# Attention, MLP and soft mixture of experts: weight halves, slot scaling and output rearranged, with extra TensorE products

### What does this kernel compute?

```python
attn = softmax(mask(q @ k.T / 8)); x = attn @ v              # x: 2304 x 512
h = x @ w_in                                                 # 512 x 2048
g = where(h >= 1, h, where(h <= -1, 0, (h + 1) ** 2 / 4))
y = g @ w_out                                                # 2048 x 512
logits = y @ phi                                             # 2304 x 32 (8 experts x 4 slots)
d = exp(logits - logits.max(0)); d /= d.sum(0) + 1e-9        # over tokens
slot_in = (d.T @ y).reshape(8, 4, 512)
slot_out[e] = maximum(slot_in[e] @ w1[e], 0) @ w2[e]         # w1: 512 x 1024, w2: 1024 x 512
c = exp(logits - logits.max(1)); c /= c.sum(1) + 1e-9        # over slots
out = c @ slot_out
```

### What does the change do?

GpSimd makes the low halves of steps 0 to 3 at ticks 4 to 7 (before: 2, 4, 6, 8). The logits of a unit are copied by VectorE before, not after, the total; the transposes take all 128 rows. The division by the total moves from the slot sums into the selection matrix. TensorE gets 19 products into bank 7, which nobody reads, between the parts of the last side chain. The last two w1 tiles come in halves as the last MLP steps free their place. Output uses 18 buffers, and every fourth tile goes out on ScalarE's queue.

```diff
-        slot_in = place("slot_in", [ROWS, DM], F32, YT_AT + 2048)
...
-        o_sb = [place(f"o_sb{i}", [P, DM], F32, c_at + 2048 * i) for i in range(NO)]
+        o_sb = [place(f"o_sb{i}", [P, DM], F32, tile_at[8] + 2048 * i) for i in range(NT - 2)]
+        o_sb += [place(f"o_sb{i}", [P, DM], F32, c_at + 2048 * (i + 2 - NT)) for i in range(NT - 2, NT)]
...
+        pool_split_at = {PRO_PHASES + f: f for f in range(POOL_SPLITS)}
...
+        out_on_act = lambda k: k % 4 == 0
...
+            def load_half(f):
+
+                n, half = divmod(f - STREAM[-N_RING], 2)
+                w = DC * EF // 2
+                sp.wait_ge(s_y, Y_USED(FF * last + f))
+                sp.dma_start(w1_sb[6 + n][:].rearrange("p c n -> p (c n)")[:, w * half:w * half + w],
+                             w1[6 + n].rearrange("(p c) n -> p (c n)", p=P)[:, w * half:w * half + w]
+                             ).then_inc(s_e[6 + n], 16)
...
+                if t - second_tick(FF * last) in [2 * f for f in STREAM[-N_RING:-1]]:
+                    load_half((t - second_tick(FF * last)) // 2)
...
-            for n in (6, 7):
-                load_expert(n)
             load_rest(9)
+            load_half(STREAM[-1])
             load_expert(EXPERTS + 2, 1)
...
             for k in range(NT):
+                if out_on_act(k):
+                    continue
                 if k % 2 == 0:
                     sp.wait_ge(s_oa, k // 2 + 1)
                 else:
                     sp.wait_ge(s_ov, k // 2 + 1)
-                for r0, rows, to in OUT_ROWS[k]:
-                    sp.dma_start(out[to:to + rows, :], o_sb[k % NO][r0:r0 + rows, :]).then_inc(s_out[k % NO], 16)
-            for i in range(NO):
-                sp.wait_ge(s_out[i], OUT_DONE(i + NO * ((NT - 1 - i) // NO)))
+                for here, there in rows_of(k):
+                    sp.dma_start(out[there, :], o_sb[k][here, :]).then_inc(s_out, 16)
+            sp.wait_ge(s_out, OUT_COUNT)
...
                 pe.wait_ge(s_lg, u + 1)
+                pe.wait_ge(s_d, u + 1)
...
-                    mm = pe.transpose(bank[:, b, 64 * j:64 * j + 64], exp_all[0:64, P * j:P * j + P],
-                                      ident[0:64, 0:64])
+                    mm = pe.transpose(bank[:, b, P * j:P * j + P], exp_all[:, P * j:P * j + P], ident[:])
...
+            def keep_busy(n):
+
+                for _ in range(n):
+                    pe.matmul(bank[:, 7, 0:U], g_hi[:, 0, 0:P], g_hi[:, 0, :], start=True, stop=True)
+
             for j in range(NJ):
                 side_turn_y(last, j)
+            pe.wait_ge(s_ga, MLP_STEPS)
+            keep_busy(3)
             side_partial(last)
+            keep_busy(2)
             side_logits(last)
+            keep_busy(9)
             side_turn_d(last)
+            keep_busy(1)
             side_slots(last)
+            keep_busy(4)
 
             pe.wait_ge(s_slotin, 1)
+            pe.wait_ge(s_acc, UNITS)
             pe.wait_ge(s_diag, DIAG_PICK)
             for c in range(DC):
-                mm = pe.matmul(bank[:, 6, SLOTS * c:SLOTS * c + SLOTS], slot_in[:, c:DM:DC], sel_sum[0:ROWS, 0, :],
+                mm = pe.matmul(bank[:, 6, SLOTS * c:SLOTS * c + SLOTS], slot_acc[:, c:DM:DC], sel_tot[0:ROWS, :],
                                start=True, stop=True)
...
             for k in range(0, TOKENS // P, 2):
                 act.wait_ge(s_o, k + 1)
-                if k >= NO:
-                    act.wait_ge(s_out[k % NO], OUT_DONE(k - NO))
-                act.activation(o_sb[k % NO][:], bank[:, k % 4, :], ACT.Copy).then_inc(s_oa, 1)
+                act.activation(o_sb[k][:], bank[:, k % 4, :], ACT.Copy).then_inc(s_oa, 1)
+                if out_on_act(k):
+                    act.wait_ge(s_oa, k // 2 + 1)
+                    for here, there in rows_of(k):
+                        act.dma_start(out[there, :], o_sb[k][here, :]).then_inc(s_out, 16)
...
                 dve.tensor_scalar(col(c_neg), col(new), -1.0, None, ALU.mult).then_inc(s_lmax, 1)
+                if u:
+                    dve.wait_ge(s_dturn, u)
+                dve.tensor_copy(exp_all[ROWS:P, :], bank[ROWS:P, bank_of["sum", u], 0:U]).then_inc(s_lg, 1)
...
-                dve.tensor_copy(exp_all[SLOTS:2 * SLOTS, :],
-                                bank[SLOTS:2 * SLOTS, bank_of["sum", u], 0:U]).then_inc(s_lg, 1)
...
+            dve.wait_ge(s_tot, UNITS + 2)
+            dve.wait_ge(s_diag, DIAG_PICK)
+            dve.tensor_scalar(sel_tot[0:ROWS, :], sel_sum[0:ROWS, 0, :], small[0:ROWS, c_tot:c_tot + 1], None,
+                              ALU.mult).then_inc(s_slotin, 1)
             side_slots(last)
-
-            dve.wait_ge(s_tot, UNITS + 2)
-            dve.wait_ge(s_acc, UNITS)
-            dve.tensor_scalar(slot_in[:], slot_acc[:], small[0:ROWS, c_tot:c_tot + 1], None,
-                              ALU.mult).then_inc(s_slotin, 1)
...
-                if k >= NO:
-                    dve.wait_ge(s_out[k % NO], OUT_DONE(k - NO))
-                dve.tensor_copy(o_sb[k % NO][:], bank[:, k % 4, :]).then_inc(s_ov, 1)
+                dve.tensor_copy(o_sb[k][:], bank[:, k % 4, :]).then_inc(s_ov, 1)
...
-                if t in split_w_at and split_w_at[t] < POOL_SPLITS:
-                    split_w_lo(split_w_at[t])
+                if t in pool_split_at:
+                    split_w_lo(pool_split_at[t])
```

More of the change, by code:

```diff
@@ L70, in build @@
         small = place("small", [P, 16])
+        sel_tot = place("sel_tot", [P, SLOTS])
         own = place("own", [P, 2, 2, MAX_NB])
@@ L156, in build @@
         c_t = place("c_t", [P, TOKENS], F32R, c_at + 12288)
-        NO = 6
         ht_sb = [place(f"ht_sb{g}", [P, EFC, P], F32, c_at + 21504 + 4096 * g) for g in range(2)]
-        o_sb = [place(f"o_sb{i}", [P, DM], F32, c_at + 2048 * i) for i in range(NO)]
+        o_sb = [place(f"o_sb{i}", [P, DM], F32, tile_at[8] + 2048 * i) for i in range(NT - 2)]
+        o_sb += [place(f"o_sb{i}", [P, DM], F32, c_at + 2048 * (i + 2 - NT)) for i in range(NT - 2, NT)]
         bank = ctx.enter_context(nc.psum_tensor("banks", [P, 8, BANK], F32))
@@ L324, in build @@
         s_o, s_oa, s_ov = sem("s_o"), sem("s_oa"), sem("s_ov")
-        s_out = [sem(f"s_out{i}") for i in range(NO)]
+        s_out = sem("s_out")
         ZERO_SEL, ZERO_ALL = 3, 4
@@ L359, in build @@
         col = lambda n: small[:, n:n + 1]
+        row = lambda n: small[0:ROWS, n:n + 1]
         quarter = col(0)
@@ L380, in drained @@
             if kind == "sum":
-                return s_lg, where[0] + 1
+                return s_tot, where[0] + 1
             if kind == "turn_d":
@@ L388, in rows_of @@
             u, j = divmod(k, NJ)
[L389 to L400, removed]
+            t0, t1 = [S * (2 * (u % 2) + n // 3) + 64 * (3 * (u // 2) + n % 3) for n in (2 * j, 2 * j + 1)]
+            if t1 == t0 + 64:
+                return [(slice(0, P), slice(t0, t0 + P))]
+            return [(slice(0, 64), slice(t0, t0 + 64)), (slice(64, P), slice(t1, t1 + 64))]
+        OUT_COUNT = 16 * sum(len(rows_of(k)) for k in range(NT))
+        out_on_act = lambda k: k % 4 == 0
+        assert STREAM[-N_RING:] == list(range(FF - N_RING, FF)) and len(STREAM) % N_RING == 0
         QUARTERS = [(GROUP, 0), (GROUP + 1, 0)]
@@ L468, in load_expert @@
                         sp.wait_ge(s_y, Y_USED(last * FF + HOME[2 * (n - 2) + 1]))
-                    elif n < 8:
-                        sp.wait_ge(s_y, Y_USED(MLP_STEPS - 1))
                     elif n == 8:
@@ L493, in load_rest @@
             def load_rest(n):
+                assert n == 9
                 kind, e = order[n]
@@ L725, in layer1 @@
                             if n == 0 and c == 0:
-                                pe.wait_ge(s_e[e], 16)
+                                pe.wait_ge(s_e[e], 32 if e >= 6 else 16)
                             mm = pe.matmul(bank[32 * j:32 * j + SLOTS, 2 * g + n, :], st_sb[:, c, :],
@@ L892, in side_logits @@
                     act.wait_ge(s_tot, u)
-                act.activation(exp_all[:, :], bank[:, bank_of["sum", u], 0:U], ACT.Exp, bias=col(c_neg), scale=1.0,
-                               accum_out=col(c_sum)).then_inc(s_d, 1)
+                act.activation(exp_all[0:ROWS, :], bank[0:ROWS, bank_of["sum", u], 0:U], ACT.Exp,
+                               bias=small[0:ROWS, c_neg:c_neg + 1], scale=1.0,
+                               accum_out=small[0:ROWS, c_sum:c_sum + 1]).then_inc(s_d, 1)
                 if u:
@@ L1049, in side_total @@
                     dve.wait_ge(s_alpha, u)
-                    dve.scalar_tensor_tensor(out=col(c_tot), in0=col(c_tot), scalar=col(c_alpha), in1=col(c_sum),
+                    dve.scalar_tensor_tensor(out=row(c_tot), in0=row(c_tot), scalar=row(c_alpha), in1=row(c_sum),
                                              op0=ALU.mult, op1=ALU.add).then_inc(s_tot, 1)
                 else:
-                    dve.tensor_copy(col(c_tot), col(c_sum)).then_inc(s_tot, 1)
```

(9 more changed lines are left out.)

### What does the profiler show before the change?

The page is one execution under the profiler, slowest core; times in us unless marked ns, Lnnn a source line. Parts: engine busy times, 40 slices in busy tenths (PEclk is TensorE's granted clock), DMA queues, the critical chain, the costliest instruction groups (busy, mean ns, idle before and its releaser), DMA issues.

```text
span 672.5 us, 20152 instructions
## 1 busy us (share of the span) xinstructions
PE 611.6 (91%) x8154; PEld 489.1 (73%) x8154; DVE 443.7 (66%) x1288; ACT 276.1 (41%) x913; POOL 169.0 (25%) x385
## 2 busy tenths in 40 slices
PE   3468889899999999999999989999999999987974
PEld 2366778788888788787888878788788988972331
DVE  4848788878778787777676758777785434434223
ACT  5646654544544454333444433353432332220112
POOL 2757233543232333122121313212231000000000
PEclk9999789999999999999999989999999999996997
DMA  8565347686443692345562264642432799657958
GB/s 264 187 213 184 112 142 228 260 285 192 138 157 117 211 287 79 104 125 184 189 216 62 101 193 136 207 164 60 149 114 81 296 431 380 251 204 308 399 217 281
DMA packets 40908, 132.97 MB, mean 198 GB/s; under 512 B 5360, under 2 KB 11504, under 8 KB 39408
## 3 DMA queue, kind: packets, MB, share of 16 engines
q1 hardware_dynamic: 40816, 131.68, 57.3%
HBM read 118.55 MB, written 13.11 MB: 196 GB/s over the span
## 4 chain that ended last, share of the span: by engine, by line
PE 80%; DVE 7%; DMA 4%; issue 4%; ACT 2%; POOL 2%; SPq 1%; DVEq 0%; ACTq 0%
PE banks L634 10%; PE banks L656 10%; PE banks L636 9%; PE banks L657 9%; PE banks L658 9%; PE banks L635 9%; PE banks L610 8%; PE banks L590 6%; DMA w_sb<-w 2%; PE banks L727 2%; POOL prob L1188 2%; DMA out<-o_sb 1%; DVE own L948 1%; DVE other L953 1%; PE banks L714 1%
## 5 line engine op out<-in xcount | busy, mean ns | idle before, releaser
L1188 POOL TENSOR_SCALAR prob<-prob,inv 128x224 f32<-128x224 f32 (+8 forms) x264 | 126.9, 499 | 326.3 <-DVE inv L973 326.3
L634 PE MATMUL banks<-x_hi,w_hi 128*128 128x384 f32 x384 | 135.9, 354 | 2.6 <-issue 1.9
L636 PE MATMUL banks<-x_hi,w_lo 128*128 128x384 f32 x384 | 130.2, 339 | 0.0
L635 PE MATMUL banks<-x_lo,w_hi 128*128 128x384 f32 x384 | 129.7, 338 | 0.0
L998 DVE SCALAR_TENSOR_TENSOR g_full<-g_a 128x384 f32<-128x384 f32 x96 | 55.7, 580 | 96.6 <-ACT g_a L864 96.1
L656 PE MATMUL banks<-w_hi,g_hi 128*128 128x512 f32 x288 | 118.6, 412 | 0.8 <-DVE y_tok L1023 0.8
L842 ACT ACTIVATE prob<-banks,shift 128x224 f32<-128x224 f32 (+8 forms) x264 | 102.0, 404 | 36.4 <-DVE shift L957 32.6
L864 ACT ACTIVATE g_a<-banks,small 128x384 f32<-128x384 f32 x96 | 55.8, 582 | 143.6 <-PE banks L636 143.5
L658 PE MATMUL banks<-w_hi,g_lo 128*128 128x512 f32 x288 | 114.6, 398 | 0.0
L657 PE MATMUL banks<-w_lo,g_hi 128*128 128x512 f32 x288 | 114.6, 398 | 0.0
L610 PEld LDWEIGHTS banks<-prob_t,v_sb 64*64 64x64 f32 x3328 | 62.0, 143 | 37.5 <-issue 37.5
(11 more groups left out here) (101 smaller groups left out, 614.4 us busy)
## 6 DMA issues: line engine op xcount, KB each, us to landing
w_lo<-w_scr SPq DMA_DIRECT2D x40, 512.0 KB, 3.2
w_hi<-w_scr SPq DMA_DIRECT2D x40, 512.0 KB, 4.6
w_sb<-w SPq DMA_DIRECT2D x9, 2048.0 KB, 12.3
qk_sb<-qk SPq DMA_DIRECT2D x32, 384.0 KB, 5.3
w_sb<-w SPq DMA_DIRECT2D x21, 512.0 KB, 9.4
v_sb<-v SPq DMA_DIRECT2D x48, 192.0 KB, 4.1
v_sb<-v SPq DMA_DIRECT2D x32, 288.0 KB, 4.4
w_raw<-w_mlp SPq DMA_DIRECT2D x16, 512.0 KB, 4.9
```

The costliest lines, as they stand in the source:

```text
L634: pe.matmul(o, wh, xh, start=(c == 0), stop=False)
L635: pe.matmul(o, wh, xl, start=False, stop=False)
L636: mm = pe.matmul(o, wl, xh, start=False, stop=(c == DC - 1))
L1188: pool.tensor_scalar(v_, v_, inv[:, s, hd, n:n + 1], 1.0, ALU.mult, ALU.mult).then_inc(s_norm, 1)
```

### What were the times without the change?

| what | us |
|---|---|
| time, median of 3 runs | 672.75 |
| time of the profiled execution | 673.82 |
| its span | 672.5 |
| TensorE busy, share of the span | 91% |
| last MLP product ends (timeline) | 600.4 |
| scaling of the slot sums, line 1122, one VectorE operation | 0.48 |
| layer 1 begins, line 727 | 614.66 |
| last product of layer 2 ends, line 757 | 651.4 |
| first output product, line 830 | 654.81 |
| first output transfer issued, line 567 | 655.98 |

### What was expected?

TensorE was taken to bound the kernel through the middle, with the change acting at the two ends. Start 3.2, slots 5.3 and output 3.3 us sum to 11.8 us, giving 661 us, range 657.5 to 666.5.

### Faster or slower?

Run time went down by 1.6%.

The changed kernel takes 662.50 us, the median of 6 runs (660.71 to 664.42), against 672.76 us (6 runs) before: a ratio of 0.984, 95% interval 0.9813 to 0.9867. By the medians that is 10.3 us less, by the ratio, which weighs all runs, 10.8 us. The profiled execution took 663.30 us; its span is 662.0 us (before: 673.82 and 672.5).

A forecast was written before the change was run, and what follows sets the result against it.

The forecast's parts named there:

- the change acts only at the two ends: Whole kernel: TensorE bounds the middle; the change acts at the start and the end, where TensorE waits for others.
- the MLP is TensorE's: MLP behind the start: TensorE bounds it, so the 3.2 us taken off before it should reach the end.
- The start: Before the MLP: moving GpSimd's first weight half frees four small VectorE operations (3.98 us, elsewhere 0.74), 3.2 us off.
- The slot chain: Last side chain, behind the MLP: logits copy, scaling of slot sums and a held TensorE clock together save 5.3 us.
- the copy: Last side chain: the logits copy runs beside the exponential, taking 0.56 us and most of alpha's wait off, 1.1 us.
- the scaling: Last side chain: the scaling of the slot sums leaves the chain, 0.5 us.
- the clock: TensorE, 610 to 620 us: unread products hold the granted clock at 1.0, saving 3.3 us and a little before 610 us.
- half of the 3.17 us and a third of the 5.00 us come back: TensorE work at clock 0.50 (610 to 615 us) and 0.67 (615 to 620 us): full clock returns 3.3 us.
- the wait for the last weights: Last weights, awaited 16.13 us: transfers begin behind layer 1's first step, so the wait moves along with the chain.
- The output: Output at the end: with 18 buffers instead of six, evacuation runs free and the transfers bind, 3.3 us off.

### Why was the prediction right in its time and wrong in its sum?

The forecast was 661 us, with 657.5 to 666.5 us as its range, and 662.5 us was measured. The time was right; of its three terms one was near (3.2 us forecast, 2.7 found), two were too large by 5.5 us together (5.3 and 3.3 us forecast, 2.5 and 0.6 found), and a fourth that was left out, 5.2 us, made up for them. That these errors cancelled is luck.

**The main cause of the gain is VectorE's early copy of the logits.** With the copy alone put back behind the total, the changed kernel took 668.1 us instead of 662.5; with the early copy as the only change, the kernel before took 668.5 us instead of 673.2. So 4.7 to 5.6 of the 10.3 us are its. The forecast counted it once, in the last side chain, at 1.1 us. But the same side chain runs beside the MLP after each of the other five units, and beside three of them attention products waited for the PSUM bank that the logits hold: 0.42, 2.15 and 0.41 us before, and 0, 1.57 and 0 us after. At the longest of these waits in the profile before, the copy ended at 392.83 us and the products began at 392.94 us, after 2.15 us of waiting, at a clock of 0.62; after the change they waited 1.57 us and ran at full clock, 1.25 us instead of 2.13. The step that failed was the premise that the change acts only at the two ends, since behind the start "the MLP is TensorE's": the MLP passed the start's gain on, as forecast, but TensorE also had waits of its own in it, and the diff changed which event frees the bank. Each of the five profiled kernels with the early copy gained 4.0 us at the five places where a copy falls beside the MLP; with the halves moved alone, and the copy late, 0.04 us was gained there.

**The start (forecast 3.2 us).** The cause was right: VectorE's four small operations took 3.98 us beside GpSimd's weight half and 1.32 us without it, and the first MLP product came 2.67 us earlier. The term was 0.5 us too large because it took the group to be undisturbed at its new place, 0.74 us: GpSimd's scaling of q, 0.51 us, now runs beside it and stretches its last operation to 0.60 us. In time the halves moved alone gave 2.6 us by the ratio of the runs (1.4 to 3.7; 1.7 by the medians), and putting them back alone cost 2.0 us (1.7 by the medians). So the start's gain reaches the end in the main; whether all of it does, the runs cannot tell. Dips of the clock that do not repeat blur it: four kernels that are the same up to step 16 were 2.94, 3.87, 4.54 and 4.56 us ahead there. The Trainium skill, "SBUF — State Buffer", section "Who interferes with whom", says that a VectorE instruction with two SBUF inputs contends with a GpSimd instruction that reads SBUF. The traces agree: both operations have such inputs, and the wait ends with GpSimd's instructions in each of the kernels with the half at its old place (3.97 to 4.31 us for the group).

**The slot chain (forecast 5.3 us: 1.1 for the copy, 0.5 for the scaling, 3.3 for the clock, and a little).** The chain from the last turn of y to layer 1 became 2.46 us shorter, layer 1 itself 0.1 us. The copy and the scaling gave what was forecast: the copy alone made this chain 0.84 us shorter, put back alone it cost 1.09 us, and 0.5 us is gone between the slot sums and the products that turn them. What fell short is the clock's part: 0.9 us instead of 3.3 us and a little. The step that failed is "half of the 3.17 us and a third of the 5.00 us come back", on two counts. The products that turn the slot sums took 2.09 us at half clock and 2.04 us at full: they are hardly bound by it. And the clock did not stay up: TensorE was busy for 3.97 of the 4.40 us ahead of layer 1, and the clock fell to 0.50 just behind its beginning, at 605 us, so that layer 1 paid what it had paid before. Only the slot sums themselves gained (1.93 us to 1.06), and without the unread products they took 1.12 us. Without the unread products the kernel took 663.85 us, 1.35 us more, within overlapping intervals. That the clock matters is seen in the kernel with the copy put back, where it stayed at 1.00 and layer 1 took 13.94 us instead of 15.7; that the products hold it there is not shown. The forecast let the wait for the last weights move along, and it did but for 0.5 us (TensorE waited 1.75 us for them instead of 1.22).

**The output (forecast 3.3 us).** It gained 0.64 us. The chain of waits named the output transfers, and the forecast read this as a lack of buffers: with more of them, it said, the transfers would bind. They bound already. With 18 buffers the last evacuation was over at 653 us, and the output still ran to 662.0 us: the DMA engines were busy at 0.93 and over from 651 to 661 us, as they had been before (0.90 and over from 657 to 671 us), and in the last 16 us of either span they moved 296 GB/s. A buffer that waits for a full queue is not a lack of buffers. With 12 transfers on either queue the output took 16.96 us instead of 17.05 in the trace, though that kernel's median, 660.3 us, leaves a small gain open. The 18 buffers were not tried alone, nor were the scaling or the w1 tiles in halves.

### What carries over to other kernels?

When an operation is moved that reads a PSUM bank, ask who waits for the bank in every place where the code runs, not only on the last chain: five copies of 0.56 us beside the MLP were worth 4.0 us, while the whole stretch behind the MLP, where most of the change lies, gained 2.6 us. A wait that ends with a transfer says "buffers" only if the DMA engines have room in that stretch; read their share first. And a term for the clock counts only for operations that a trace shows to follow the clock, and only if it stays up until they run.

### What was not expected of the hardware?

- GpSimd's four 128x256 operations and the scaling behind them (22.60 to 25.84 us), back to back, stretched a single VectorE operation from 0.17 to 3.34 us: it did not get in between them. The scaling alone, 0.51 us, stretched one to 0.60 us.
- Eight products of 96x128 weights with 32 columns took 2.04 us at full clock (1.00) and 2.09 us at half (0.50); their weight loads were busy for 1.94 us at both. That the loads bind them fits this, but no run tests it.
- Dips of the clock decide single microseconds: with code that does not differ, the granted clock fell to 0.64 from 92 to 96 us in the changed kernel and not at all from 60 to 108 us in the one without the unread products, and the lead at step 16 varied by 1.6 us from kernel to kernel, so a term of that size in one profile is not a cause until two kernels show it.
